# Clustered attention and two MLPs: value products in groups of eight every second block, with scores and transposes alternating by tile

**Profiler page.** How to read it: one execution, slowest core, us unless ns; L and a number is a source line. 1 busy time by engine, 2 the same in 40 slices (tenths; PEclk the granted TensorE clock), 3 DMA queues, 4 the chain that set the end, 5 groups by cost and what they waited for, 6 DMA issues and landing times.

```text
span 785.8 us, 13626 instructions
## 1 busy us (share of the span) xinstructions
PE 767.1 (98%) x4370; PEld 676.0 (86%) x4370; DVE 539.3 (69%) x1026; ACT 487.1 (62%) x972; POOL 264.1 (34%) x287
## 2 busy tenths in 40 slices
PE   5799999999999999999999999999999999999997
PEld 3677777777777999999999999999899899899896
DVE  4888988888875643433433365598888888888876
ACT  2788888888774333433433443477777777777774
POOL 2555654655545930000000145642222222222222
PEclk9899999999999999999999999999999999999999
DMA  7667556746612410000000034310000001001001
GB/s 190 132 167 188 142 128 175 179 105 170 147 35 75 114 41 1 1 1 1 0 0 0 14 120 125 102 41 1 0 6 36 1 0 40 0 0 40 0 0 40
DMA packets 24465, 50.26 MB, mean 64 GB/s; under 512 B 3952, under 2 KB 6000, under 8 KB 24432
## 3 DMA queue, kind: packets, MB, share of 16 engines
q1 hardware_dynamic: 24400, 49.81, 24.5%
q10 hardware_dynamic: 32, 0.05, 0.0%
HBM read 26.25 MB, written 3.15 MB: 37 GB/s over the span
## 4 chain that ended last, share of the span: by engine, by line
PE 93%; DVE 3%; DMA 1%; ACT 1%; SPq 1%; issue 0%; POOL 0%; DVEq 0%; ACTq 0%
PE bank_s L1093 33%; PE bank_t L1050 17%; PE bank_o L1050 17%; PE bank_o L988 8%; PE bank_t L970 8%; PE bank_s L944 8%; DMA q_op<-q_lo 1%; PE bank_o L920 1%; DMA raw_k<-in_kT 1%; PE bank_o L937 0%; DVE neg_max L703 0%; DVE q_lo L672 0%; PE bank_o L928 0%; ACT probs L479 0%; DVE el_q L853 0%
## 5 line engine op out<-in xcount | busy, mean ns | idle before, releaser
L419 POOL TENSOR_TENSOR g_lo<-el_q,g_hi 128x384 fp32r<-128x384 f32 x64 | 65.2, 1019 | 198.9 <-ACT g_hi L605 198.9
L353 POOL TENSOR_SCALAR probs<-probs,row_inv 128x768 f32<-128x768 f32 x96 | 85.9, 908 | 91.3 <-DVE row_inv L716 91.3
L703 DVE TENSOR_REDUCE neg_max<-bank_s 128x1 f32<-128x768 f32 x96 | 87.3, 951 | 6.2 <-PE bank_s L944 6.2
L479 ACT ACTIVATE probs<-bank_s,neg_max 128x768 f32<-128x768 f32 x96 | 85.8, 899 | 9.0 <-DVE neg_max L703 8.8
L970 PEld LDWEIGHTS bank_t<-ident,probs 128*128 128x128 f32 x576 | 66.3, 142 | 26.6 <-POOL probs L353 12.8
L1050 PE MATMUL bank_t<-x_hi,win_lo 128*128 (+1 forms) x256 | 86.1, 336 | 0.0
L1050 PE MATMUL bank_o<-x_hi,win_lo 128*128 (+1 forms) x256 | 86.1, 336 | 0.0
L1050 PE MATMUL bank_t<-x_hi,win_hi 128*128 (+1 forms) x256 | 85.9, 336 | 0.0
L1093 PE MATMUL bank_s<-g_hi,wout_hi 128*128 128x384 f32 x256 | 85.9, 336 | 0.0
L1050 PE MATMUL bank_t<-x_lo,win_hi 128*128 (+1 forms) x256 | 85.9, 336 | 0.0
L1050 PE MATMUL bank_o<-x_lo,win_hi 128*128 (+1 forms) x256 | 85.9, 336 | 0.0
(11 more groups left out here) (117 smaller groups left out, 1646.6 us busy)
## 6 DMA issues: line engine op xcount, KB each, us to landing
stage<-in_w SPq DMA_DIRECT2D x32, 256.0 KB, 2.9
stage<-in_m SPq DMA_DIRECT2D x32, 256.0 KB, 2.7
k_op<-k_hi SPq DMA_DIRECT2D x32, 192.0 KB, 3.1
q_op<-q_hi SPq DMA_DIRECT2D x16, 384.0 KB, 4.4
raw_q<-in_qT SPq DMA_DIRECT2D x8, 384.0 KB, 3.3
raw_k<-in_kT SPq DMA_DIRECT2D x8, 384.0 KB, 4.0
k_op<-k_lo SPq DMA_DIRECT2D x16, 192.0 KB, 4.8
q_op<-q_lo SPq DMA_DIRECT2D x16, 192.0 KB, 5.3
```

Source lines behind the costliest of these rows:

```text
L353: pool.tensor_scalar(probs[:, t % 4], probs[:, t % 4], row_inv[:, t % 4:t % 4 + 1], 1.0, ALU.mult, ALU.mult).then_inc(normed, 1)
L419: pool.tensor_tensor(g_lo[:, f % NG], el_q[:, f % 4], g_hi[:, f % NG].bitcast(F32), ALU.subtract).then_inc(r_ready, 1)
L479: act.activation(probs[:, t % 4].rearrange("p (i n) -> p i n", i=2), bank_s[:, 2 * (t % 2):2 * (t % 2) + 2, 0:HALF], ACT.Exp, bias=neg_max ...
L703: dve.tensor_reduce(neg_max[:, t % 4:t % 4 + 1], bank_s[:, 2 * (t % 2):2 * (t % 2) + 2, 0:HALF], mybir.AxisListType.XY, ALU.max, negate=Tr ...
```

**Old kernel.**

| what | value |
|---|---|
| median of 3 runs | 786.45 us (785.19 to 787.46) |
| the profiled execution's own time | 787.84 us |
| its span | 785.8 us |
| PE busy | 767.1 us (98%) |
| PEld busy | 676.0 us (86%) |
| DVE busy | 539.3 us (69%) |
| ACT busy | 487.1 us (62%) |
| POOL busy | 264.1 us (34%) |
| chain that ended last | PE 93%, DVE 3%, DMA 1%, ACT 1% |

**Reference program.**

```python
q_assign = np.argmax(np.einsum('bhsd,hcd->bhsc', q_n, c_n), axis=-1)
k_assign = np.argmax(np.einsum('bhsd,hcd->bhsc', k_n, c_n), axis=-1)
mask = q_assign[:, :, :, None] == k_assign[:, :, None, :]
scores = scale * np.matmul(q, k.transpose(0, 1, 3, 2))
scores = np.where(mask, scores, -1000000000.0)
scores = scores - np.max(scores, axis=-1, keepdims=True)
attn = np.exp(scores)
attn = attn / (np.sum(attn, axis=-1, keepdims=True) + 1e-09)
return np.matmul(attn, v).astype(np.float32)
```

**Change tried.** On TensorE the two tiles' scores are no longer issued together: each tile's scores are followed by the transposes of one older tile. The value products of two blocks are issued together at the end of every odd block. VectorE and ScalarE get a matching order: on VectorE a maximum and a copy alternate, on ScalarE the second copy comes before the second exponential. The arithmetic, the buffers and the semaphores stay as they are.

```diff
@@ ScalarE, att_block @@
                 exps(g, 2 * i)
                 if ahead and i == 0:
                     copy_scores(g + 1)
-                exps(g, 2 * i + 1)
                 if not (first and two < 0):
                     copy_turned(g, two)
+                exps(g, 2 * i + 1)
@@ VectorE, att_block @@
                 row_max(g, 2 * i)
-                row_max(g, 2 * i + 1)
                 if not (first and one < 0):
                     copy_turned(g, one)
+                row_max(g, 2 * i + 1)
+                if not (first and two < 0):
+                    copy_turned(g, two)
                 if ahead and i == 0:
                     find_cluster(g + 1, 0)
                     find_cluster(g + 1, 1)
...
                 if ahead and i == 3:
                     low_q(g + 1, 0)
                     low_q(g + 1, 1)
-                if not (first and two < 0):
-                    copy_turned(g, two)
@@ TensorE, att_block @@
                 if scoring:
                     scores(g, 2 * i)
-                    scores(g, 2 * i + 1)
                 if not (first and one < 0) and (scoring or one < 0):
                     turn(g, one)
                 if ahead and i == 0:
                     cluster_scores(g + 1)
-                if not (first and i < VFIRST):
-                    third = (i - VFIRST) % BLOCKS
-                    values(g if i >= VFIRST else g - 1, third // 3, third % 3, ahead)
-                if ahead and i == 0:
-                    turn_scores(g + 1)
+                if scoring:
+                    scores(g, 2 * i + 1)
                 if ahead and i == 3:
                     turn_clusters(g + 1)
                 if not (first and two < 0) and (scoring or two < 0):
                     turn(g, two)
+                if ahead and i == 0:
+                    turn_scores(g + 1)
+                if i % 2 and not (first and i < VFIRST):
+                    for third in ((i - VFIRST) % BLOCKS, (i - VFIRST) % BLOCKS + 1):
+                        values(g if i >= VFIRST else g - 1, third // 3, third % 3, ahead)
```

**Forecast.** The prediction took TensorE to bound the attention stage; waits making two blocks 9.5 us against 8.6 cost 20 us over some 23 pairs, side work 3 more: forecast 809 us, range 793 to 828.

**Outcome.** Run time went up by 2.5%.

| | before | after |
|---|---|---|
| median | 786.0 us (784.93 to 787.46, 5 runs) | 805.74 us (805.08 to 806.94, 5 runs) |
| ratio to before | | 1.0251, 95% interval 1.0238 to 1.0264 |
| span of the profiled execution | 785.8 us | 803.9 us |
| start of the first MLP's products on TensorE | 245.03 us | 263.13 us |

The kernel became 2.5% slower, 19.7 us. In the two traces the MLPs begin 18.10 us later and the spans differ by 18.1 us (the profiled executions took 787.84 and 805.91 us): all of it was lost in the attention stage.

What follows compares the result with a forecast made beforehand.

Steps and rivals of the forecast that it cites:

- TensorE is the bound before, and the work itself doesn't change: Attention stage: TensorE bounds steady blocks without idle time, about 4.3 us each, some 207 us over 48; no work is removed.
- TensorE alone would need about 8.7 us for two blocks, as before: TensorE, two attention blocks: the number of switches stays about the same, so near 8.7 us.
- The other engines can't follow in the even block, and the odd block's last transposes come late: Even block: TensorE through in about 2.95 us; odd block's last transposes written only to 6.65; two blocks 9.5 us against 8.6.
- The chain is VectorE's: guard and reciprocal hold the maximum and the copy: VectorE: guard and reciprocal await the second exponential, done 4.75; odd block's maximum ends 5.7, first copy 6.25 us.
- the sum: Chain added up from an even block's start: scores ready 0.8 us, last transposes to 6.65, value products 2.85, total 9.5.
- VectorE and ScalarE run dry under the value products, so nothing is won back: Joined value products: during their 2.85 us VectorE and ScalarE run out of work, so no lost time is recovered.
- Side work at the ends of even blocks adds 3 us: Ends of even blocks: clusters and low parts of the context add an estimated 3 us.

**Why the prediction was right.**

The prediction was 809 us, in a range of 793 to 828; the changed kernel took 805.74 us against 786.0, ratio 1.0251 (1.0238 to 1.0264). The main cause is the joining of the value products: added alone to the kernel before, it took 807.4 us against 786.3. Blocks without value products hand VectorE and ScalarE their work faster than they finish it, so TensorE waits there, and by the end of the joined value products these engines have run out of work. That the two score tiles and the one transposed tile in PSUM set how far the engines can run apart is an argument; no run changed their number. Of four comparisons three show the joining to cost time:

| compared | without joining | with joining |
|---|---|---|
| kernel before, joining alone added | 786.3 us | 807.4 us |
| changed order, transposes a tile later, value products at a block's end | 793.6 us | 806.0 us |
| changed order (without joining, the value products at their old place) | 796.3 us | 805.7 us |
| changed order, value products at a block's end | 810.1 us | 805.7 us |

In the first three joining costs 9 to 21 us. The second is the cleanest: it differs by the joining alone, no copy on VectorE waits for value products in it, and the idle time ahead of the transposes is 1.5 us without joining and 14.2 with it. In the last row joining seems to gain 4.4 us: with value products behind the second transposes of every block, VectorE's copies wait 16.0 us for them, against 8.7 in the changed kernel, and moving them ahead of the second tile's scores took 13.8 us off. The parts don't add up: joining alone made the kernel 21 us slower, the alternating order with value products in every block 10 us at their old place and 24 at a block's end, both together 20. Nor are the waits the same: with joining alone, the transposes waited for the copies of the tile just before them (9.6 us idle), cluster transposes and value products for other copies (7.4 us).

- *TensorE is the bound before, and the work itself doesn't change.* Right. A pair of heads took 27.42 us with TensorE busy throughout, and 30.33 us after, with nearly the same busy time on VectorE (94.95 and 95.02 us in four pairs) and ScalarE (90.19 and 90.92).
- *TensorE alone would need about 8.7 us for two blocks, as before.* A little high. By the starts of the new timeline, waits taken off, it is 8.45 us, against 8.64 for two blocks before. With the alternating order and value products in every block it was 8.81 us: alternating costs TensorE 0.17 us in two blocks, joining gives back 0.36. Transposes followed by value products take 0.78 us, followed by scores 0.58, and the joined value products take 2.73 us, in two groups 2.88. The Trainium skill's page TensorEngine Tiling (Array Packing), under Key Properties, says that changing the tiling mode drains TensorE; the 0.20 us at the step from 128 columns of weights to 64 agrees with that, though no run here separates a drain from another cost of the switch. The net gain, some 0.2 us per two blocks, was real and was drowned.
- *The other engines can't follow in the even block, and the odd block's last transposes come late.* Right, and close in size. From the start of an even block the forecast had the odd block's first maximum end at 5.7 us, its copy at 6.25, the value products begin at about 6.65 and take 2.85, so 9.5 us in all. In a stretch of two blocks without cluster work the trace has 5.65, 6.12, 6.68 and 2.73, and 9.41 in all. On the mean of a pair's three stretches, two of them with cluster work, it is 30.33 / 3 = 10.11 us against 27.42 / 3 = 9.14 before, 0.97 more; forecast was 0.9.
- *The chain is VectorE's: guard and reciprocal hold the maximum and the copy.* Too narrow, and the step that the runs corrected. Three chains end within 0.4 us there: GpSimd's scaling at 161.45 us, ScalarE's copy at 161.44, VectorE's copy at 161.80. With the transposes a tile later, so that they needn't wait for that scaling, the kernel took 805.95 us; with the guard also moved behind the maximum and the copy, 807.92. Opening one chain only gave the wait to the next. Halving the exponential and the scaling and leaving out the maximum, which shortens them all, gave 13.5 us back (the kernel before gained 2.3 by it). That the sum came so close by VectorE's chain alone is in part luck: the two chains that it left out end at the same time.
- *VectorE and ScalarE run dry under the value products, so nothing is won back.* Right: VectorE had been idle for 1.74 us and ScalarE for 1.47 when the next even block's work came, 0.7 and 0.1 us of it under the value products and the rest under the scores and transposes behind them. The Trainium skill's page Perfetto Trace Analysis, under Optimization Strategy, says that interleaving stretches that have different most-contended engines may improve performance. Two runs agree: parting the value products again gave 9.4 and 12.3 us. The one that put them behind the second transposes of every block (810.09 us) does not.
- *Side work at the ends of even blocks adds 3 us.* No run took it out, but the size fits. In one pair of heads by the starts of the scores (98.85 to 126.22 us before, 104.43 to 134.76 after) the two stretches with cluster work became 0.98 and 1.17 us longer, the one without 0.81; the 0.53 us more in a pair are an estimated 4 us over the eight pairs. Side work is in the other stretch too: ScalarE's 0.98 us for the high part of the context stands between its second exponential and the copy that ends at 161.44.
- *The rest* is the alternating order. With value products in every block and transposes a tile later the kernel was still 7.3 us slower than before, ratio 1.0077 (1.0054 to 1.0101), with hardly any wait ahead of the transposes. Cutting two tiles' scores into two groups makes them 0.81 + 0.79 us in place of 1.51; over the 48 blocks that is an estimated 4 us, from the rows of the timelines. Another 2 us or so is a wait that the idle time doesn't show: in one block of each pair the weight loads of the second half of the transposes stand 0.28 us for VectorE's copy, and the weight loads of all transposes waited 2.5 us for it from 30 to 240 us. About 1 us stays open.

**What to carry to other kernels.**

When the bound engine has two kinds of work, one that feeds the others and one that doesn't, the second kind is their time to catch up: gathering it saves a switch (here some 0.4 us per two blocks, about 9 us by estimate over the 24) and costs the overlap, which was more: 9 to 21 us net in three comparisons. Deeper buffers between the engines might change that; no run here tried it. Write down the chain for the stretch that gets no such work, engine by engine, before joining anything. And where several chains end together, the releaser that a profile names is only one of them, so expect nothing from shortening it alone.

**What the runs showed that was not expected.**

- The removal of the largest named wait changed nothing: 15.1 us ahead of the transposes (from 30 to 260 us) were put down to the scaling on GpSimd, and with the transposes a tile later, which takes away the need for it, the time went from 805.74 to 805.95 us, and the idle time ahead of them from 14.1 to 14.2 us (from 30 to 240 us).
- A named releaser can be wrong by coincidence: with that later turn, transposes at 159.97 us were put down to GpSimd, although their tile had been scaled a block earlier; ScalarE's copy had ended at 159.82.
- Where the value products stand in a block mattered as much as their grouping: behind the second transposes 810.09 us, ahead of the second tile's scores 796.34 us, since a copy in VectorE's queue that waits for them (16.0 us from 30 to 240 us, none at the other place) holds up everything behind it.
